# Two of eight remainders in seven late tiles formed by an accumulating DMA inside SBUF

**Profile.** How to read it: one execution, slowest core, us unless ns; L and a number is a source line. 1 busy time by engine, 2 the same in 40 slices (tenths; PEclk the granted TensorE clock), 3 DMA queues, 4 the chain that set the end, 5 groups by cost and what they waited for, 6 DMA issues and landing times.

```text
span 1389.8 us, 21611 instructions
## 1 busy us (share of the span) xinstructions
PE 1345.5 (97%) x7408; PEld 823.5 (59%) x7408; DVE 1309.7 (94%) x1641; ACT 1208.5 (87%) x1750; POOL 640.4 (46%) x420
## 2 busy tenths in 40 slices
PE   7989999999999999999999999999999999999987
PEld 3766566666665665666665665666655555555545
DVE  5677999999999999999999999999999999999998
ACT  4678998989989999988988998988888889998885
POOL 0003444445445444444445545554545555555554
PEclk9999999999999999999999999999999999999999
DMA  8975666667557656656555656555555546555443
GB/s 270 284 241 144 139 157 154 147 129 164 112 124 160 158 115 142 140 114 133 118 127 117 130 115 139 117 131 117 107 113 117 113 86 124 112 120 111 88 97 73
DMA packets 97707, 187.59 MB, mean 135 GB/s; under 512 B 11136, under 2 KB 57664, under 8 KB 97600
## 3 DMA queue, kind: packets, MB, share of 16 engines
q0 software_dynamic: 29808, 98.10, 38.2%
q1 hardware_dynamic: 67792, 88.12, 21.6%
HBM read 50.60 MB, written 37.49 MB: 63 GB/s over the span
## 4 chain that ended last, share of the span: by engine, by line
PE 58%; DVE 28%; issue 8%; DMA 2%; ACT 2%; POOL 1%; SPq 0%; ACTq 0%; POOLq 0%
PE h_ps L572 21%; PE o_ps L602 7%; DVE den L1156 7%; PE o_ps L587 7%; PE o_ps L589 7%; DVE num L1162 6%; DVE num L1180 6%; DVE g_hi L1151 5%; PE d L487 5%; PE d L549 2%; PE d L505 2%; PE d L474 2%; PE d L480 2%; DMA spec<-s_out 1%; DVE num L1183 1%
## 5 line engine op out<-in xcount | busy, mean ns | idle before, releaser
L1248 POOL TENSOR_TENSOR g_lo<-num,sq 128x940 fp32r<-128x940 f32 (+1 forms) x205 | 467.6, 2281 | 80.5 <-DVE num L1162 79.1
L1237 POOL DMA_DIRECT2D den<-sq x207 | 181.6, 877 | 552.7 <-ACT sq L828 332.8
L572 PE MATMUL h_ps<-yt_hi,win_hi 128*128 128x470 f16 (+1 forms) x832 | 300.8, 361 | 1.8 <-DVE num L1183 1.8
L587 PE MATMUL o_ps<-g_hi,wout_hi 128*128 128x470 bf16 (+1 forms) x832 | 298.9, 360 | 0.7 <-DVE g_hi L1151 0.7
L572 PE MATMUL h_ps<-yt_hi,win_lo 128*128 128x470 f16 (+1 forms) x832 | 298.7, 359 | 0.0
L572 PE MATMUL h_ps<-yt_lo,win_hi 128*128 128x470 f16 (+1 forms) x832 | 298.7, 359 | 0.0
L589 PE MATMUL o_ps<-g_hi,wout_lo 128*128 128x470 bf16 (+1 forms) x832 | 298.2, 359 | 0.0
L602 PE MATMUL o_ps<-g_lo,wout_word 128*128 128x470 f32 (+1 forms) x832 | 241.2, 411 | 20.9 <-POOL g_lo L1248 19.7
L1183 DVE SCALAR_TENSOR_TENSOR num<-num,coef,h_ps 128x940 f32<-128x940 f32 (+1 forms) x208 | 245.1, 1179 | 7.4
L1156 DVE SCALAR_TENSOR_TENSOR den<-den,g_hi 128x940 f32<-128x940 f32 (+1 forms) x208 | 248.0, 1192 | 0.4 <-DVE coef L1085 0.2
L1180 DVE TENSOR_TENSOR num<-h_ps,num 128x940 f32<-128x940 f32 (+1 forms) x208 | 231.8, 1114 | 15.3 <-ACT num L831 14.4
(11 more groups left out here) (162 smaller groups left out, 1551.7 us busy)
## 6 DMA issues: line engine op xcount, KB each, us to landing
den<-sq POOLq DMA_DIRECT2D x199, 470.0 KB, 4.4
z_in<-spec SPq DMA_DIRECT2D x96, 128.0 KB, 3.2
spec<-s_out SPq DMA_DIRECT2D x96, 128.0 KB, 3.0
xw<-in_x SPq DMA_DIRECT2D x31, 384.0 KB, 4.8
out_t<-o_sb SPq DMA_DIRECT2D x25, 470.0 KB, 4.5
spec<-s1w SPq DMA_DIRECT2D x56, 192.0 KB, 3.1
zp_in<-spec SPq DMA_DIRECT2D x22, 480.0 KB, 5.3
inv_in<-in_inv SPq DMA_DIRECT2D x96, 64.0 KB, 2.4
```

What stands on the lines that cost most here:

```text
L572: mm = pe.matmul(h_ps[q % 2][:, j, 0:cols(q)], w[:, h, f * P:(f + 1) * P], y[t % 2][:, h, 0:cols(q)], start=i == 0, stop=i == len(terms) - 1)
L587: pe.matmul(o_ps[:, h, 0:w], wout_hi[:, f, h * P:(h + 1) * P], g_hi[q % 3][:, j, 0:w], start=f == 0, stop=False)
L1248: pool.tensor_tensor(g_lo[r % 2][:, :, 0:cols(r)], ring(num, r), ring(sq, r), ALU.mult).then_inc(n_g, 1)
```

**Old kernel.**

| | us |
|---|---|
| median of 3 runs | 1392.64 (1391.53 to 1392.67) |
| profiled execution | 1391.96 |
| its span | 1389.8 |
| TensorE busy | 1345.5 (97%) |
| VectorE busy | 1309.7 (94%) |
| ScalarE busy | 1208.5 (87%) |
| GpSimd busy | 640.4 (46%) |
| TensorE clock granted, mean | 0.996 of full |

**Computes.**

```python
def _attn_ref(x, w_r, w_i, b_r, b_i):            # x (4, 3008, 256)
    X = np.fft.rfft(x, axis=1)
    Xr, Xi = (X.real.astype(np.float32), X.imag.astype(np.float32))
    Yr = Xr @ w_r - Xi @ w_i + b_r
    Yi = Xr @ w_i + Xi @ w_r + b_i
    lam = 0.01
    Yr = np.sign(Yr) * np.maximum(np.abs(Yr) - lam, 0.0)
    Yi = np.sign(Yi) * np.maximum(np.abs(Yi) - lam, 0.0)
    y = np.fft.irfft(Yr + 1j * Yi, n=x.shape[1], axis=1)
    return y.astype(np.float32)

def _moe_ref(x, w_in, w_out, a, b):              # x (12032, 256), w_in (256, 2048), w_out (2048, 256)
    h = x @ w_in
    h2 = h * h
    h3 = h2 * h
    P = a[0] + a[1] * h + a[2] * h2 + a[3] * h3
    Q = 1.0 + np.abs(b[0]) * np.abs(h) + np.abs(b[1]) * h2
    g = P / (Q + 1e-06)
    return (g @ w_out).astype(np.float32)
```

**Change tried.** In tiles 18 to 24 (slots 144 to 199), for the slots whose number is 0 or 4 modulo 8, VectorE's remainder operation goes away. Instead ScalarE adds 1 to `num` in place, g_hi becomes a plain product, the multiplying back gives the negative, (-1.000001 - den) * g_hi, and an accumulating DMA inside SBUF, issued by GpSimd, adds `den` onto `num` (470 KB). In these slots the multiplying back stands at the head of VectorE's slot, the product g_lo one place later on GpSimd, and g_lo's matmuls one slot later on TensorE, where the next group's g_lo matmuls come behind the first layer. From slot 144 on the three rings have five buffers; the fifth lies in `xw`.

```diff
--- before.py
+++ after.py
@@ -163,6 +163,36 @@
     return r + 3 if late(r) else r + 2
 
 
+DEEP = -(-(S2_SLOTS[-1] + 4) // SLOTS) * SLOTS
+
+
+def by_dma(r):
+
+    return DEEP <= r < NS - SLOTS and r % SLOTS in (0, 4)
+
+
+def place(q):
+
+    return q % 4 if q < DEEP else (q - DEEP) % 5
+
+
+def former(q):
+
+    if q < DEEP + 4:
+        return q - 4
+    return q - 5 if q > DEEP + 4 else -1
+
+
+def rests(r):
+
+    return sum(1 for u in range(r + 1) if not by_dma(u))
+
+
+def returns(r):
+
+    return 16 * sum(1 for u in range(r + 1) if by_dma(u))
+
+
 def s1_place(g):
 
     return g % 8 if g < S1N + 4 else g % 4
@@ -287,6 +317,7 @@
         s_q = [sem(f"s_q{i}") for i in range(4)]
         n_n2, n_n3, n_hi, n_back, n_rest, n_g = (sem(n) for n in ("n_n2", "n_n3", "n_hi", "n_back", "n_rest", "n_g"))
         n_gv, eo_last, n_sum = sem("n_gv"), sem("eo_last"), sem("n_sum")
+        n_one, s_back = sem("n_one"), sem("s_back")
 
         block = ctx.enter_context(nc.Block())
 
@@ -313,8 +344,15 @@
         def cols(q):
             return tile_cols(q // SLOTS)
 
+        FIFTH = {id(tiles): xw[:, i].rearrange("p r d -> p (r d)") for i, tiles in enumerate((num, sq, den))}
+
+        def flat(tiles, q):
+            if place(q) == 4:
+                return FIFTH[id(tiles)][:, 0:GB * cols(q)]
+            return tiles[place(q)][:, 0:GB * cols(q)]
+
         def ring(tiles, q):
-            return tiles[q % 4][:, 0:GB * cols(q)].rearrange("p (j n) -> p j n", j=GB)
+            return flat(tiles, q).rearrange("p (j n) -> p j n", j=GB)
 
         zp_count = []
         for t in range(NT):
@@ -678,14 +716,19 @@
                 done = [r for r in (q - 3, q - 2) if 0 <= r < NS and f2_slot(r) == q]
                 for r in done:
                     group_f2_hi(r)
+                behind = by_dma(q - 4)
+                if behind:
+                    group_f2_lo(q - 4)
                 for r in done:
-                    if r < NS - 2:
+                    if r < NS - 2 and not by_dma(r) and not behind:
                         group_f2_lo(r)
                 if q == NS + 1:
                     group_f2_lo(NS - 2)
                     group_f2_lo(NS - 1)
                 if q + 2 < NS:
                     group_f1(q + 2)
+                if behind:
+                    group_f2_lo(q - 3)
                 if q - 3 in S2_AT:
                     c = S2_AT[q - 3]
                     pe.wait_ge(e4, c)
@@ -818,13 +861,16 @@
                 act.wait_ge(f1, q + 1)
                 if q and q % SLOTS == 0 and q // SLOTS in SET_STARTS:
                     load_scales(set_of(q // SLOTS))
-                if q >= 4:
-                    act.wait_ge(n_rest, q - 3)
+                if former(q) >= 0:
+                    if by_dma(former(q)):
+                        act.wait_ge(s_back, returns(former(q)))
+                    else:
+                        act.wait_ge(n_rest, rests(former(q)))
                 act.activation(ring(den, q), h, ACT.Abs, scale=r_abs).then_inc(n_den, 1)
                 if laid is not None:
                     lay_bias(laid, d1[:, :])
-                if q >= 4:
-                    act.wait_ge(n_g, q - 3)
+                if former(q) >= 0:
+                    act.wait_ge(n_g, former(q) + 1)
                 act.activation(ring(sq, q), h, ACT.Square, scale=r_sq).then_inc(n_sq, 1)
                 if c is not None:
                     below(c, d1)
@@ -898,6 +944,9 @@
                     else:
                         act.activation(o_sb[t % 2][:, 0, 0:tile_cols(t)], o_ps[:, 0, 0:tile_cols(t)], ACT.Identity,
                                        scale=a_out[:, 0:1]).then_inc(eo, 1)
+                if by_dma(q):
+                    act.wait_ge(n_n3, q + 1)
+                    act.activation(ring(num, q), ring(num, q), ACT.Identity, bias=1.0).then_inc(n_one, 1)
                 if q < NS:
                     if q == 0:
                         act.wait_ge(n_sum, 1)
@@ -1148,11 +1197,20 @@
                 dve.wait_ge(n_n3, r + 1)
                 if r >= 3:
                     dve.wait_ge(f2h, r - 2)
+                if by_dma(r):
+                    dve.wait_ge(n_one, returns(r) // 16)
+                    dve.tensor_tensor(g_hi[r % 3][:, :, 0:w], ring(num, r), ring(sq, r), ALU.mult).then_inc(n_hi, 1)
+                    return
                 dve.scalar_tensor_tensor(out=g_hi[r % 3][:, :, 0:w], in0=ring(num, r), scalar=1.0, in1=ring(sq, r),
                                          op0=ALU.add, op1=ALU.mult).then_inc(n_hi, 1)
 
             def multiplied(r):
                 dve.wait_ge(n_hi, r + 1)
+                if by_dma(r):
+                    dve.scalar_tensor_tensor(out=ring(den, r), in0=ring(den, r), scalar=-(1.0 + 1e-6),
+                                             in1=g_hi[r % 3][:, :, 0:cols(r)],
+                                             op0=ALU.subtract, op1=ALU.mult, reverse0=True).then_inc(n_back, 1)
+                    return
                 dve.scalar_tensor_tensor(out=ring(den, r), in0=ring(den, r), scalar=1.0 + 1e-6,
                                          in1=g_hi[r % 3][:, :, 0:cols(r)],
                                          op0=ALU.add, op1=ALU.mult).then_inc(n_back, 1)
@@ -1163,13 +1221,15 @@
                                          op0=ALU.add, op1=ALU.subtract).then_inc(n_rest, 1)
 
             def lower(r):
-                dve.wait_ge(n_rest, r + 1)
+                dve.wait_ge(n_rest, rests(r))
                 dve.wait_ge(f2, r - 1)
                 if r == NS - 2:
                     dve.wait_ge(n_g, NS - 3)
                 dve.tensor_tensor(g_lo[r % 2][:, :, 0:cols(r)], ring(num, r), ring(sq, r), ALU.mult).then_inc(n_gv, 1)
 
             for q in range(NS + 2):
+                if by_dma(q - 2):
+                    multiplied(q - 2)
                 if q < NS:
                     h, top = h_ps[q % 2][:, :, 0:cols(q)], ring(num, q)
                     if q == 0:
@@ -1196,7 +1256,7 @@
                             dve.wait_ge(s_ff, 16)
                             dve.tensor_scalar(c5_scaled[i - set_of(LATE_TILES[0])][:, :], c5_sb[:, :],
                                               coef[0:ROWS, i, 0:1], None, ALU.mult).then_inc(k_c5, 1)
-                if 0 <= q - 2 < NS and late(q - 2):
+                if 0 <= q - 2 < NS and late(q - 2) and not by_dma(q - 2):
                     multiplied(q - 2)
                 if q == 0:
                     evacuate_s1(2 * S1N, d1[:, :])
@@ -1231,10 +1291,18 @@
         def _(pool):
             def tail(q):
 
-                w = GB * cols(q)
                 pool.wait_ge(n_den, q + 1)
                 pool.wait_ge(n_sq, q + 1)
-                pool.dma_start(den[q % 4][:, 0:w], sq[q % 4][:, 0:w], accum_op=ALU.add).then_inc(s_q[q % 4], 16)
+                pool.dma_start(flat(den, q), flat(sq, q), accum_op=ALU.add).then_inc(s_q[q % 4], 16)
+
+            def product(r):
+                if by_dma(r):
+                    pool.wait_ge(s_back, returns(r))
+                else:
+                    pool.wait_ge(n_rest, rests(r))
+                if r >= 2:
+                    pool.wait_ge(f2, r - 1)
+                pool.tensor_tensor(g_lo[r % 2][:, :, 0:cols(r)], ring(num, r), ring(sq, r), ALU.mult).then_inc(n_g, 1)
 
             for i in range(4, 8):
                 pool.wait_ge(s_w[i], 16)
@@ -1242,12 +1310,15 @@
                 pool.tensor_scalar(weight(win_hi, wout_word, i), stage(i), wo_scale[:, 0:1], None, ALU.mult).then_inc(w_word, 1)
             for q in range(NS + 2):
                 for r in [r for r in (q - 3, q - 2) if 0 <= r < NS and f2_slot(r) == q and not on_vector(r)]:
-                    pool.wait_ge(n_rest, r + 1)
-                    if r >= 2:
-                        pool.wait_ge(f2, r - 1)
-                    pool.tensor_tensor(g_lo[r % 2][:, :, 0:cols(r)], ring(num, r), ring(sq, r), ALU.mult).then_inc(n_g, 1)
+                    if not by_dma(r):
+                        product(r)
+                if by_dma(q - 2):
+                    pool.wait_ge(n_back, q - 1)
+                    pool.dma_start(flat(num, q - 2), flat(den, q - 2), accum_op=ALU.add).then_inc(s_back, 16)
                 if q + 1 < NS:
                     tail(q + 1)
+                if by_dma(q - 3):
+                    product(q - 3)
 
 
 # ---- launch: layouts only
```

**Effect.** New time over old: 1.0202, so slower.

| | before | after |
|---|---|---|
| median, us | 1391.53 (5 runs, 1390.36 to 1392.67) | 1419.71 (5 runs, 1418.05 to 1421.6) |
| span of the profiled execution, us | 1389.8 | 1417.6 |
| VectorE busy, us | 1309.7 | 1326.9 |
| ScalarE busy, us | 1208.5 | 1218.6 |
| GpSimd busy, us | 640.4 | 661.9 |

The ratio is 1.0202, 95% interval 1.0191 to 1.0213: the change costs 28 us, 2.0 us for each of the 14 slots that it alters.

The account below looks back on a forecast made before the run. VectorE was taken as the bound, about 43.4 us a tile; without 14 remainders 41.3, but TensorE and ScalarE close behind made it 42.2. Saving 1.2 us a tile, 8.4 in all, gave 1384.2 us, range 1378 to 1391.

Parts of the forecast that it names:

- The product for g_hi stays one operation: VectorE in altered slots: the product for g_hi remains a single operation with the same 1128 ns.
- takes the remainder, 1.05 us on that chain, out of 14 slots: VectorE's chain of waits: removing 14 remainders saves 14.7 us, or 2.1 us a tile, giving 41.3 us.
- The late product is then still ahead of TensorE's later place for it.: GpSimd's g_lo in altered slots: transfer lands after about 4.4 us, and the product still precedes TensorE's later use.
- The added transfers should hide.: GpSimd's queue: it idles 1.98 us before its own issue, where the added transfer's 0.88 us fits.
- strongest way to the slower side: Added transfer ahead of denominator's sum: sums land 1.5 to 2 us late, starving VectorE, 1400 us; slower given 0.12.
- Three engines at 41.3 to 41.5 us ... I estimate 42.2 us: Altered tiles: VectorE 41.3, TensorE 41.4, ScalarE 41.5 us will not run without gaps, so 42.2 us a tile.

**Why the prediction was wrong.**

The prediction was 1384.2 us, 8.4 faster; measured were 1419.7, 28 slower, outside its range.

**The main cause.** In these traces VectorE, with two inputs in SBUF, and GpSimd's product, which reads SBUF, do not run at the same time. Whoever is first goes on, and the other stands still inside its instruction. The change puts 14 of GpSimd's products g_lo right ahead of the next slot's product, 4.67 us at a stretch, and VectorE's multiplying back stands still until both are done: 3.3 to 3.5 us instead of 1.13, in 13 slots. In the last, the remainder that the next product waits for is held by the late product alone, 3.10 us. Together that is 32.1 us over the usual. In the changed kernel, in the kernel before and in each of the six others that were run, every VectorE operation on 128x940 with both inputs in SBUF that took over 1.16 us, from 1003 us on, ended 0.99 to 1.01 us behind the end of a product. The kernel before with 14 extra products that nobody reads took 1419.05 us, as much as the changed kernel; with a memset of about 2 us in the same places it took 1391.38, as much as without (1391.15). With the 14 late products cut to 8 columns a block the changed kernel took 1393.7 us. That agrees with the Trainium skill, "SBUF — State Buffer", section "Who interferes with whom": a VectorE instruction with two SBUF inputs contends with a GpSimd instruction that reads SBUF, and not with one that only writes; the ports that the two share are an exclusive lock.

That the extra products cost just as much as the change is chance. With them 24.6 us were held and nothing was saved; in the changed kernel 32.1 us were held, 14.7 saved on VectorE's chain, and its idle time grew by 10.6.

**Why the kernel before hid it.** There the product starts on the end of the remainder, and the two operations of VectorE that follow read h from PSUM, with only one input in SBUF. From the timelines of VectorE and GpSimd in the trace of before:

```profile
1151.29 1.13 DVE L1180 TENSOR_TENSOR num<-h_ps,num 128x940 f32<-128x940 f32 x1
1152.45 1.19 DVE L1183 SCALAR_TENSOR_TENSOR num<-num,coef,h_ps 128x940 f32<-128x940 f32 x1
1153.56 1.32 DVE L1156 SCALAR_TENSOR_TENSOR den<-den,g_hi 128x940 f32<-128x940 f32 x1
```

```profile
1151.46 2.42 POOL L1248 TENSOR_TENSOR g_lo<-num,sq 128x940 fp32r<-128x940 f32 x1
1155.86 0.88 POOL L1237 DMA_DIRECT2D den<-sq  x1 [1.98 <-PE o_ps L602]
1157.07 2.18 POOL L1248 TENSOR_TENSOR g_lo<-num,sq 128x940 fp32r<-128x940 f32 x1 [0.34 <-DVE num L1162]
```

The two operations fill 2.27 us, from 1151.29 to 1153.56, and a product takes 2.18 us at the median. Each slot has room for one product beside VectorE, and for no second one. The first product shown runs to 1153.88, past their end, and the multiplying back is held by the rest of it: 1.32 us instead of 1.13.

**"The product for g_hi stays one operation", "takes the remainder, 1.05 us on that chain, out of 14 slots".** Right for the operations taken away, but the sum had no term for the ones that stay growing longer: it put that at nothing, and it was 33.0 us. The plain product takes 1130 ns and 14 remainders are gone, 15.8 us of busy time (14 x 1.13) or 14.7 us on the chain. VectorE's busy time still rose by 17.2 us; with the 15.8 added back, the other operations grew by 33.0 us. Its idle time rose by about 10.6 us more (27.8 of span less 17.2), 9.0 of it ahead of the first operation on h, where it waits for ScalarE's start of the numerator (24.3 us after, 15.3 before). 33.0 - 15.8 + 10.6 = 27.8 us.

**"The late product is then still ahead of TensorE's later place for it."** This is the step that failed: the prediction let the product of an altered slot wait for its added transfer and counted only whether TensorE, which reads its result, would still get it in time. It had to be tested as well against VectorE, which stood still beside it for 32.1 us in all. The held multiplying back in the rows above, 1.32 us long, was the hint.

The start was wrong too. The product did not start when its transfer had landed, 4.5 us after the issue at 1155.53, at 1160.00, but at 1163.28: GpSimd takes up its work in program order, and the next denominator's sum, to be issued ahead of the product, waited 5.04 us for ScalarE. In the 14 slots the product starts 0.3 to 4.6 us behind the landing. By then the next slot's product is due as well, and so the two run back to back, in all of these slots but the last. No run tried the product ahead of that issue.

Nor was the product well ahead of TensorE's place. In all 14 slots the first matmul of this g_lo starts 0.05 us behind the product's end. In ten of them no idle time of TensorE shows before it, but in two it has stood idle for 2.4 us. One of these:

```profile
1141.86 1.12 PE L640 MATMUL o_ps<-g_lo,wout_word 128*128 128x470 f32 x4 [2.43 <-POOL g_lo L1305]
```

This is not what cost the time: from 1003 to 1370 us VectorE idled 12.5 us in the changed kernel and 13.4 with the late products cut to 8 columns, which end about 2 us sooner.

**"The added transfers should hide."** Not wholly. A denominator's sum issued 1.30 us behind an added transfer landed after 6.68 us, where 4.4 is the median. With the late products cut to 8 columns, cutting the transfers to 8 columns too took 4.6 us off. A late sum was the prediction's strongest way to the slower side, at 1400 us. It exists, but it is not the cause: with the transfer cut to 8 columns alone the changed kernel still took 1416.95 us, and with neither transfer nor ScalarE's added operation, only the late products, it took 1426.59.

**"Three engines at 41.3 to 41.5 us ... I estimate 42.2 us" a tile.** Too hopeful even without the main cause. With late products and transfers both cut to 8 columns (1388.44 us), the tile takes 42.8 us from one output eviction to the next in the middle tiles, and 44.4 in the first two, where it was 43.5 and 43.7. The kernel as a whole gained 0.18% (0.08 to 0.28%), about 2.5 us, of the 14.7. Of the rest, VectorE's idle time takes 8.4 us (11.4 against 3.0, 1003 to 1370 us) and its operations held for less than 2.5 us in all take 3.1 (6.2 against 3.1). Part of that has the main cause's form turned round: the multiplying back, moved to the head of its slot, keeps the product before it waiting, 3.01 us instead of 2.19, on the chain. How much of the idle time is that, and how much ScalarE's added operation, no run tells apart.

**What to carry to other kernels.**

Before work is moved on or off GpSimd, lay its SBUF-reading operations beside VectorE's timeline and mark VectorE's operations with two SBUF inputs: in this kernel only the stretches in which VectorE has one input in PSUM and one in SBUF were free for GpSimd (2.27 us a slot), and a GpSimd memset, which only writes, cost nothing in the 14 places where it was tried. An operation that is deferred "because its reader has time" can still hit a third engine. Where an instruction's median duration is unchanged and its longest is three times that, as here (1130 and 3539 ns), suspect that it is held from inside: look for what ends one normal duration before it ends.

**What the runs showed of the hardware that was not expected.**

- VectorE did not get in between two products that follow each other on GpSimd: it stood ready at 1165.42, the pair ran on to 1167.95. In the kernel before with the extra products, the second of a pair (at 1066.50) begins before the first has ended (1066.77), so the records show no gap to enter.
- The time held counts as busy, inside the instruction. A VectorE at 46.94 of 48 us was in part standing still.
- GpSimd's memset of 128x2048 float32, 1.93 us on average, cost VectorE nothing that shows: 14 of them changed the time by a ratio of 1.0005 (0.9995 to 1.0015).
- GpSimd's product is held in the same way: where VectorE's multiplying back had just begun, it took 3.0 us instead of 2.2, in each of the 14 altered slots.
